# Dense stage of a mixture-of-experts chain: six groups of 512 rows instead of eight groups of 384

**Profile.** One profiled execution on the slowest core, in us unless ns is written; L12 is line 12 of the kernel. 1 busy time (PEld: TensorE's weight loads), 2 busy tenths in 40 slices (PEclk: granted clock), 3 DMA queues, 4 the chain that ended last, 5 costly groups with the idle time before them and its releaser, 6 DMA issues.

```text
span 992.9 us, 15493 instructions
## 1 busy us (share of the span) xinstructions
PE 924.4 (93%) x5986; PEld 882.4 (89%) x5986; DVE 559.9 (56%) x960; ACT 375.7 (38%) x538; POOL 184.4 (19%) x207
## 2 busy tenths in 40 slices
PE   2589999999958999999999999999999999999996
PEld 0467978888847999999998999999999999999995
DVE  5998787746554665666644444454454444545442
ACT  7998897846343444544431010101101010011101
POOL 5335253532851311100000010000101010010101
PEclk9799999999958999999999999999999999999998
DMA  9996964330368877766421010000001010000000
GB/s 174 129 185 93 131 115 66 41 58 1 129 215 288 282 254 237 228 199 212 138 70 52 1 48 1 27 23 24 25 1 48 1 40 9 25 24 1 24 2 24
DMA packets 201782, 90.57 MB, mean 91 GB/s; under 512 B 150479, under 2 KB 196831, under 8 KB 201700
## 3 DMA queue, kind: packets, MB, share of 16 engines
q1 hardware_dynamic: 188772, 62.92, 28.6%
q0 software_dynamic: 4288, 14.18, 4.1%
q10 hardware_dynamic: 8640, 12.39, 3.7%
HBM read 69.72 MB, written 19.72 MB: 90 GB/s over the span
## 4 chain that ended last, share of the span: by engine, by line
PE 84%; ACT 4%; DMA 3%; issue 3%; DVE 3%; SPq 2%; POOL 1%; POOLq 0%; ACTq 0%; DVEq 0%
PE psum L2083 30%; PE psum L2095 15%; PE psum L2034 10%; PE psum L2047 10%; PE psum L1786 4%; PE psum L1795 4%; PE psum L1776 2%; PE psum L1831 2%; PE psum L1812 2%; PE psum L1834 2%; PE psum L1765 1%; PE psum L1767 1%; ACT L1386 1%; PE psum L2004 1%; DMA group_work<-x_scratch,sorted_id 1%
## 5 line engine op out<-in xcount | busy, mean ns | idle before, releaser
L2083 PE MATMUL psum<-xT_parts,w_parts 128*128 128x384 f32 x1728 | 318.5, 337 | 1.6 <-issue 1.6
L2083 PEld LDWEIGHTS psum<-xT_parts,w_parts 128*128 128x128 f32 x1728 | 303.9, 188 | 1.9 <-issue 1.9
L1368 DVE TENSOR_TENSOR group_work<-group_work,psum 128x384 f32<-128x384 f32 x96 | 53.3, 555 | 235.0 <-ACT group_work L1743 234.9
L1743 ACT ACTIVATE group_work<-psum 128x384 f32<-128x384 f32 x96 | 47.2, 491 | 364.3 <-PE psum L2083 359.6
L2095 PE MATMUL psum<-w_parts,act_parts 128*128 128x384 f32 x864 | 168.0, 338 | 1.7 <-DVE act_parts L1375 1.7
L2095 PEld LDWEIGHTS psum<-w_parts,act_parts 128*128 128x128 f32 x864 | 152.4, 188 | 4.4 <-DVE act_parts L1375 4.4
L638 POOL DMA_INDIRECT out<-group_work,sorted_id x24 | 23.4, 977 | 535.2 <-ACT group_work L1750 530.4
L2034 PE MATMUL psum<-xT_parts,expert_parts 128*128 128x400 f32 x576 | 120.1, 354 | 0.0
L2047 PE MATMUL psum<-act_parts,expert_parts 128*128 128x400 f32 x576 | 115.8, 346 | 0.0
L2034 PEld LDWEIGHTS psum<-xT_parts,expert_parts 128*128 128x128 f32 x576 | 106.5, 193 | 0.2
L2047 PEld LDWEIGHTS psum<-act_parts,expert_parts 128*128 128x128 f32 x576 | 105.9, 190 | 0.2
(11 more groups left out here) (201 smaller groups left out, 1054.4 us busy)
## 6 DMA issues: line engine op xcount, KB each, us to landing
group_work<-in_w SPq DMA_DIRECT2D x128, 192.0 KB, 3.4
yT_scratch<-group_work ACTq DMA_DIRECT2D x8, 600.0 KB, 6.0
arena<-in_q SPq DMA_DIRECT2D x24, 192.0 KB, 4.2
arena<-in_k SPq DMA_DIRECT2D x24, 192.0 KB, 4.1
arena<-in_v SPq DMA_DIRECT2D x24, 192.0 KB, 4.1
x_scratch<-x_all SPq DMA_DIRECT2D x24, 192.0 KB, 1.9
group_work<-yT_scratch SPq DMA_DIRECT2D x8, 576.0 KB, 3.8
xs_scratch<-group_work POOLq DMA_DIRECT2D x7, 576.0 KB, 4.8
```

Source lines behind the costliest of these rows:

```text
L1368: link(nc.vector.tensor_tensor(sig[:, w % 2, :], sig[:, w % 2, :], psum[:, w % 2, 0:GW], ALU.mult))
L2083: last = nc.tensor.matmul(psum[:, b, 0:GW], wt[:, i, k, f * P:(f + 1) * P], x_p[:, j, g % 2, k, 0:GW], start=(k == n == 0), stop=(k == KC ...
```

**Timings so far.**

| | value |
|---|---|
| time, median of 3 | 992.68 us (992.22 to 993.64) |
| time of the profiled execution | 994.66 us |
| its span | 992.9 us |
| TensorE busy | 924.4 us, 93% of the span |
| VectorE, ScalarE, GpSimd busy | 559.9, 375.7, 184.4 us |
| mean granted TensorE clock | 0.976 of full speed |
| gate and value matmuls (L2083) | 1728, 30% of the chain that ended last |
| output matmuls (L2095) | 864, 15% of that chain |

**Computes.**

```python
def _moe2_ref(x, w_gate, w_val, w_out) -> np.ndarray:
    g = x @ w_gate                            # 3072 x 384 @ 384 x 1536
    silu = g * (1.0 / (1.0 + np.exp(-g)))
    val = x @ w_val
    return (silu * val @ w_out).astype(np.float32)   # 3072 x 1536 @ 1536 x 384

def reference(**kwargs):
    attn_out = _attn_ref(**attn_kwargs)
    B, H, S, D = attn_out.shape               # 4, 8, 768, 48
    x = np.ascontiguousarray(attn_out.transpose(0, 2, 1, 3)).reshape(B * S, H * D)
    x = _moe_ref(x=x, **moe_kwargs)
    return _moe2_ref(x=x, **moe2_kwargs)
```

**Patch.** The dense stage works in `ND` = 6 groups of `TD` = 4 tiles, so `WD` = 512 rows. The matmuls of gate and value, the sigmoid and the VectorE operations have 512 columns instead of 384. The output matmuls keep their shape; a group has four output tiles in four PSUM banks instead of three. The dense stage gets buffers of its own (`xd`, `yT_in`, `sig`, `osb`, `act_d`), laid over the memory that held the experts' rows, weights and columns. Expert groups beyond the eighth (there are none with these inputs: 576 matmuls of L2034 are eight groups of 72) always use row buffer 1.

```diff
@@ -48,6 +48,9 @@
     GW = TG * P
     EXTRA = 16
     GE = GW + EXTRA
+    TD = 4
+    ND = NT // TD
+    WD = TD * P
@@ -201,21 +204,39 @@
-        work = ph("group_work", [P, RAW * PIECE + 2 * TG * DM + KC * GW + 2 * KC * GE + 2 * GW + 2 * DPIECE])
...
-        yT_in = carve(KC, GW)
-        x_sort = yT_in.rearrange("p k n -> p (k n)").rearrange("p (i d) -> p i d", i=TG)
...
-        sig = carve(2, GW)
...
+        w_raw = st_sb("expert_raw", [P, RAW, PIECE])
+        x_p_0 = st_sb("xT_parts_0", [P, 2, KC, GE], F32R)
+        xg_0 = st_sb("x_rows_0", [P, TG, DM])
+        x_sort = st_sb("x_rows_sorted", [P, TG, DM])
+        xg_1 = st_sb("x_rows_1", [P, TG, DM])
+        y_sb = st_sb("y_columns", [P, 2, KC, GE])
+        xg_last = st_sb("x_last_rows", [P, 2, GW])
+        we_p = st_sb("expert_parts", [P, SLOTS, 2, PIECE], F32R)
+        x_p_1 = st_sb("xT_parts_1", [P, 2, KC, GE], F32R)
+        act_p = st_sb("act_parts", [P, 2, 2, GE], F32R)
...
+        stage.close()
+
+        ph("gap_0", [P, RAW * PIECE])
+        xd_0 = ph("dense_xT_parts_0", [P, 2, KC, WD], F32R)
+        yT_in = ph("dense_yT", [P, KC, WD])
+        ph("gap_1", [P, 2 * KC * GE + 2 * TG * DM - 3 * KC * WD])
+        sig = ph("dense_act", [P, 2, WD])
+        ph("gap_2", [P, TG * DM - 2 * WD])
+        osb = ph("dense_out", [P, 2, TD, DM])
+        ph("gap_3", [P, 2 * KC * GE + 2 * GW - 2 * TD * DM])
+        xd_1 = ph("dense_xT_parts_1", [P, 2, KC, WD], F32R)
+        act_d = ph("dense_act_parts", [P, 2, 2, WD], F32R)
...
@@ -836,12 +864,13 @@
             sp.wait_ge(s_yst, needed)
-            sp.dma_start(yT_in, yT_dram[:, 0:GW].rearrange("(k p) n -> p k n", p=P)).then_inc(s_gl0, 16)
+            sp.wait_ge(s_xTp, KC * (NG - 1))
+            sp.dma_start(yT_in[:], yT_dram[:, 0:WD].rearrange("(k p) n -> p k n", p=P)).then_inc(s_gl0, 16)
@@ -1354,26 +1383,26 @@
-            for g in range(NG):
+            for g in range(ND):
                 for f in range(FFC):
                     w = g * FFC + f
 
                     dve.wait_ge(s_sig, w + 1)
-                    link(nc.vector.tensor_tensor(sig[:, w % 2, :], sig[:, w % 2, :], psum[:, w % 2, 0:GW], ALU.mult))
+                    link(nc.vector.tensor_tensor(sig[:, w % 2, :], sig[:, w % 2, :], psum[:, w % 2, :], ALU.mult))
...
-                    high, low = act_p[:, 0, w % 2, 0:GW], act_p[:, 1, w % 2, 0:GW]
+                    high, low = act_d[:, 0, w % 2], act_d[:, 1, w % 2]
@@ -1733,20 +1762,20 @@
-                for i in range(TG):
-                    act_e.wait_ge(s_ot, g * TG + i + 1)
+                for i in range(TD):
+                    act_e.wait_ge(s_ot, g * TD + i + 1)
                     nc.scalar.activation(osb[:, g % 2, i, :], psum[:, 4 + i, 0:DM], ACT.Copy).then_inc(s_ob, 1)
@@ -2080,30 +2109,30 @@
-                            last = nc.tensor.matmul(psum[:, b, 0:GW], wt[:, i, k, f * P:(f + 1) * P],
-                                                    x_p[:, j, g % 2, k, 0:GW], start=(k == n == 0),
+                            last = nc.tensor.matmul(psum[:, b, :], wt[:, i, k, f * P:(f + 1) * P],
+                                                    xd[g % 2][:, j, k], start=(k == n == 0),
                                                     stop=(k == KC - 1 and n == len(PRODUCTS) - 1))
...
-                for i in range(TG):
+                for i in range(TD):
                     if f == 0 and g > 0:
-                        pe.wait_ge(s_ob, (g - 1) * TG + i + 1)
+                        pe.wait_ge(s_ob, (g - 1) * TD + i + 1)
...
-            for w in range(NG * FFC + 1):
+            for w in range(ND * FFC + 1):
                 g, f = divmod(w, FFC)
-                if w < NG * FFC:
+                if w < ND * FFC:
                     gv(w)
                 if w >= 1:
                     dn(w - 1)
```

More of the change, by code:

```diff
@@ L200, in build, with st_sb @@
         phase.close()
-        work = ph("group_work", [P, RAW * PIECE + 2 * TG * DM + KC * GW + 2 * KC * GE + 2 * GW + 2 * DPIECE])
-        carve = carver(work)
-        w_raw = carve(RAW, PIECE)
-        xg = carve(2, TG, DM)
-        yT_in = carve(KC, GW)
-        x_sort = yT_in.rearrange("p k n -> p (k n)").rearrange("p (i d) -> p i d", i=TG)
-        y_sb = carve(2, KC, GE)
-        osb = y_sb.rearrange("p a k n -> p a (k n)")[:, :, 0:TG * DM].rearrange("p a (i d) -> p a i d", i=TG)
-        sig = carve(2, GW)
[L213 to L218, removed]
+        stage = ExitStack()
+        def st_sb(name, shape, dt=F32):
+            return stage.enter_context(nc.sbuf_tensor(name, shape, dt))
+        w_raw = st_sb("expert_raw", [P, RAW, PIECE])
[8 more added lines that the diff above has]
+        act_p = st_sb("act_parts", [P, 2, 2, GE], F32R)
+        x_p = (x_p_0, x_p_1)
+        xg = (xg_0[:], xg_1[:])
+        stage.close()
[9 more added lines that the diff above has]
+        act_d = ph("dense_act_parts", [P, 2, 2, WD], F32R)
+        ph("gap_4", [P, SLOTS * 2 * PIECE + 2 * KC * GE + 4 * GE - 2 * KC * WD - 4 * WD])
+        xd = (xd_0, xd_1)
+        raw = ph("dense_weights_raw", [P, 2, DPIECE])
         w_p = ph("w_parts", [P, 2, 3 * KC * FF], F32R)
@@ L375, in x_slot, with rows_loaded @@
             return t % 2 if t < NG else 1
+        def rows_loaded(t):
+            return 32 * ((t + 1) // 2 if t < NG else NG // 2 + t - NG + 1)
         def prepared_ahead(w):
@@ L382, in down_done @@
             if f == FFC - 1:
-                eng.wait_ge(s_ot, TG * (g + 1))
+                eng.wait_ge(s_ot, TD * (g + 1))
             else:
@@ L390, in x_tile @@
         def x_tile(slot, i):
-            return xg[:, slot, i] if i < TG else xg_last[:, slot]
+            return xg[slot][:, i] if i < TG else xg_last[:, slot]
         w1_v = w1.rearrange("e (k p) f -> p e k f", p=P)
@@ L618, in _ @@
                         pool.wait_ge(s_xf[i], 16)
-                    pool.dma_start(xs_dram[0:GW, :].rearrange("(i p) d -> p i d", p=P), xg[:, 0]).then_inc(s_xs0, 16)
+                    pool.dma_start(xs_dram[0:GW, :].rearrange("(i p) d -> p i d", p=P), xg[0]).then_inc(s_xs0, 16)
                     pool.wait_ge(s_x3, 16)
@@ L626, in _ @@
             link(nc.gpsimd.memset(begin[:], 0.0))
-            link(nc.gpsimd.tensor_scalar(begin[:, 0:MG], tab[0:1, 1, 0:MG], float(GW), 16.0, ALU.is_lt, ALU.mult))
+            link(nc.gpsimd.tensor_scalar(begin[:, 0:MG], tab[0:1, 1, 0:MG], float(WD), 16.0, ALU.is_lt, ALU.mult))
             half = 8
@@ L632, in _ @@
             nc.gpsimd.tensor_copy(tab[0:1, 3, 0:1], begin[:, 0:1]).then_inc(s_need, 1)
-            for g in range(NG):
-                for i in range(TG):
-                    t = g * TG + i
+            for g in range(ND):
+                for i in range(TD):
+                    t = g * TD + i
                     pool.wait_ge(s_ob, t + 1)
@@ L800, in load_rows @@
                 first = sp.value_load(tab[0:1, 1, t:t + 1], min_val=0, max_val=TOK)
-                if t >= 2:
+                slot = x_slot(t)
+                if t >= NG:
+                    sp.wait_ge(s_xTp, KC * t)
+                    sp.wait_ge(s_xl[slot], rows_loaded(t) - 32)
+                elif t >= 2:
                     sp.wait_ge(s_xTp, KC * (t - 1))
[L804 to L807, removed]
+                    after(sp, s_xl[slot], rows_loaded(t - 2))
+                sp.dma_start(xg[slot], xs_dram[ds(first, GW), :].rearrange("(i p) d -> p i d", p=P)
+                             ).then_inc(s_xl[slot], 16)
+                sp.dma_start(xg_last[0:EXTRA, slot], xs_dram[ds(first + GW, EXTRA), :]).then_inc(s_xl[slot], 16)
             def load_group(t):
@@ L843, in load_group_yT @@
                 sp.wait_ge(s_gT, KC * g)
-                sp.dma_start(yT_in, yT_dram[:, g * GW:(g + 1) * GW].rearrange("(k p) n -> p k n", p=P)
+                sp.dma_start(yT_in[:], yT_dram[:, g * WD:(g + 1) * WD].rearrange("(k p) n -> p k n", p=P)
                              ).then_inc(s_gl, 16)
@@ L852, in _ @@
             sp.sem_inc(s_yall, 1)
-            for g in range(1, NG):
+            for g in range(1, ND):
                 load_group_yT(g)
             for i in range(2):
-                sp.wait_ge(s_out[i], 16 * TG * (NG // 2))
+                sp.wait_ge(s_out[i], 16 * TD * (ND // 2))
         @block.vector
@@ L1301, in x_evac @@
                         dve.wait_ge(s_h, FC * (t - 1))
-                high, low = x_p[:, 0, x_slot(t), k], x_p[:, 1, x_slot(t), k]
+                high, low = x_p[x_slot(t)][:, 0, k], x_p[x_slot(t)][:, 1, k]
                 if t > 0:
@@ L1356, in split @@
                         dve.wait_ge(s_gv, FFC * (g - 1))
-                high, low = x_p[:, 0, g % 2, k, 0:GW], x_p[:, 1, g % 2, k, 0:GW]
+                high, low = xd[g % 2][:, 0, k], xd[g % 2][:, 1, k]
                 link(nc.vector.tensor_copy(high, yT_in[:, k]))
@@ L1367, in _ @@
                     dve.wait_ge(s_sig, w + 1)
```

(36 more changed lines are left out.)

**After the run.** New time over old: 0.9974, so close to no change.

| | before | after |
|---|---|---|
| time, median of 20 runs each | 992.57 us (991.0 to 995.14) | 990.31 us (987.51 to 993.34) |
| ratio, 95% interval | | 0.9974 (0.9965 to 0.9983) |
| time of the profiled execution | 994.66 us | 991.06 us |
| its span | 992.9 us | 989.3 us |
| start of the first gate and value matmul | 525.94 us | 523.10 us |

The change makes the kernel 0.26% faster, 0.17% to 0.35%; the forecast was 0.6%, with a range that ended 0.3 us short of the measured time.

What follows compares the result with a forecast made beforehand. The prediction took TensorE as busy nearly all the time at full granted clock in the dense stage. Its terms, -5.8 - 1.5 - 0.5 + 1.9 = -5.9 us, gave 986.8 us, range 984.0 to 990.0.

Steps and rivals of the forecast that it cites:

- gate and value with output matmuls, at their steady pace: Dense stage: 1728 matmuls at 175.5 ns become 1296 at 229.5 ns, 5.8 us less; 864 output matmuls unchanged.
- waits at the borders between groups: Dense stage: 0.22 us at each of seven borders vanishes, as longer matmuls hide copy, sigmoid and VectorE; 1.5 us less.
- start of the stage: Dense stage's first step: its wait goes too, perhaps 0.5 us less.
- end of the stage: After the last matmuls: exposed sigmoid and VectorE about 0.6 us more, four scatters instead of three at 1.27 us; 1.9 us more.
- The rival named in the prediction: Dense stage: matmul time grows wholly with columns, 235 ns; borders keep waits, end costs 1.9 us: 994.9 us; slower given 0.04.

**Why the kernel gained less than half of what was predicted.**

The dense stage was forecast to save 5.9 us; the medians moved by 2.3 us and the ratio by 0.26%. Four terms made the sum. They are judged here by the traces of the kernel before and of the changed kernel, the latter once with a fall of the clock at the start of the stage and once without.

| term | predicted | without the fall | with it |
|---|---|---|---|
| gate and value with output matmuls, at their steady pace | -5.8 us | -0.6 us | -0.6 us |
| waits at the borders between groups | -1.5 us | -1.7 us | -1.7 us |
| start of the stage | -0.5 us | -0.8 us | +0.7 us |
| end of the stage | +1.9 us | +0.8 us | +0.8 us |
| sum | -5.9 us | -2.3 us | -0.8 us |

**The main cause is the mis-sized first term: a matmul has hardly any fixed cost that wider operands could save.** The prediction compared the experts' matmuls of 400 columns (182 ns) with the dense stage's of 384 (176 ns), took the 6 to 7 ns between them as 0.4 ns a column, concluded that 15 of the 176 ns are fixed, and put a matmul of 512 columns at 228 to 231 ns. It measured 233 ns: 3.3 ns more than the 229.5 of the sum, on 1296 matmuls 4.3 us. A kernel whose six groups streamed 512, 448, 384, 320, 256 and 192 columns measured 232.8, 203.6, 176.1, 147.2, 118.9 and 110.6 ns: 0.445 ns a column and 5 ns fixed, down to 256 columns. So 432 matmuls fewer save 432 x 5 ns = 2.2 us, not 5.8.

The extrapolation was eight times as long as its base: an error of 0.04 ns a column over 128 columns is 5 ns on each of 1296 matmuls, 6.6 us. And the base didn't give the 15 ns: 6 to 7 ns over 16 columns are 0.375 to 0.44 ns a column, 8 to 32 ns fixed and 224 to 232 ns at 512 columns. The trace before also had a second pace for 384 columns, 174.4 ns in the odd groups, by which the difference is nearer to 8 ns.

The same term put the output matmuls at no change ("stay as they are"). They kept their number and shape, but nine took 1.577 us before and twelve take 2.113 us, 175.2 and 176.1 ns each, which on 864 is 0.8 us more. Gate and value alone went from 303.0 to 301.7 us, 1.3 us less.

The Trainium skill, "TensorE: Matmul & The Clock Gate", section "Back-to-back issue gap", gives N / 2.4 + 2.5 ns for the distance between isolated matmuls of N columns at full clock. By it an estimate for 512 columns is 216 ns; the trace has 233 ns, so the slope doesn't agree here, while its small fixed part is nearer to the measured 5 ns than the prediction's 15 ns was.

**The place of the buffers took back most of the rest of that term.** A step is the 18 gate and value matmuls of one block and the output matmuls behind them. The change also gave the dense stage buffers of its own, in other places. With these new buffers and eight groups of 384 rows a step takes 4.75 us in every group; in the kernel before it was 4.747 us in even groups, counted from 0, and 4.72 us in odd ones. 96 x 4.75 = 456.0 us against 96 x 4.7335 = 454.4 us before: 1.6 us. Six groups of 512 rows are 72 steps of 6.303 us, 453.8 us. That is 2.2 us less than eight groups in the new buffers, as 432 x 5 ns says, but only 0.6 us less than before. The pace was measured at 384 rows, with eight groups in one trace of the new buffers and two of the old. Which address or distance between rows does it, and why, was not tried. The whole kernel with eight groups in the new buffers had a ratio of 1.0013 (0.9998 to 1.0028), which agrees but proves nothing by itself.

**The borders were right.** The prediction said that at a border the chain of copy, sigmoid and VectorE is longer than the 18 matmuls that hide it, and that longer matmuls would hide it. The seven borders cost 0.22 to 0.30 us each before, 1.7 us in all, and much the same with the new buffers and 384 rows (0.24 us each); with 512 rows all five cost nothing. With six groups whose gate and value matmuls alone were narrowed, to 448 columns (3.66 us for 18) in the second group and to 384 (3.17 us) in the third, the border waits came back, at 0.3 and 0.9 us, while the chain that they hide took 3.75 us there. So the mechanism is shown. In its detail, at one border of the kernel before, the first output matmul started 0.19 us late, behind VectorE's last operation, and the second another 0.11 us late; the load of its stationary operand, VectorE's result, had not been able to start ahead.

**The start was right in one execution and wrong in the other.** The wait for the first activation fell away: the first 36 matmuls and the nine or twelve output matmuls behind them took 8.94 us before, 1.0 us above their steady pace, and 10.72 us after, 0.2 us above. But in one of three traces with this start TensorE's idle time of 1.9 us between the experts and the dense stage was followed by a granted clock of 0.50, the 1.2 GHz level, and the same work took 12.27 us, 1.8 us above the pace. The three traces with eight groups had 1.6 to 1.8 us of idle time there and no fall, but the longest, 2.0 us in the kernel with the six widths, had none either, so the idle time alone doesn't decide. The prediction had not asked for the clock at this place. That the throttle follows from what the engine did before agrees with the Trainium skill, "TensorE: Matmul & The Clock Gate", section "What's actually happening", which adds that where the work falls in a free-running observation decides; the two traces with the same idle time and another clock fit that. How often the fall happens is not known from three traces.

**The end was sized rightly but counted on another base.** From the end of the last gate and value matmul to the end of the span it took 12.93 us before and 14.79 or 14.82 us after, 1.9 us more, as said: 0.56 us by longer sigmoid and VectorE operations and 1.27 us by a fourth scatter. But the first term counts all output matmuls, also those of the last two blocks. They lie behind that point, where other work hides them, and grew from 18 to 24 matmuls, 1.07 us that the stretch ahead of it no longer holds. What the end adds to the sum is 1.9 - 1.07 = 0.8 us.

**The rival named in the prediction was half right.** It said that the matmul's whole time grows with its columns, 235 ns. That is nearly what was measured, 233 ns. It was wrong on the borders, whose waits it kept: they gave 1.7 us, and so the kernel still came out faster.

Without the fall of the clock the terms add up to -2.3 us, as the medians have it. With the fall it is -0.8 us, so the traces do not explain all of the 2.3 us if the fall is frequent. What is ahead of the dense stage differs by 2.1 us between two executions of the same kernel, and an effect of the change there is neither shown nor excluded.

**What to carry to other kernels.**

Before you count on wider matmuls, read the cost of one at two widths that lie as far apart as the change, from a stream that is never interrupted; two neighbouring widths can't give the fixed part. A border between groups is free once the matmuls that hide it take longer than the chain behind it, here 4.19 us against 3.75. In a stage where TensorE is always busy a wider tile gives mostly what its borders cost (here 1.7 us), and it pays for that at the end, where more work is exposed. Count each stretch once: if all matmuls are in one term, the end may only hold what goes beyond them.

**What the runs showed of the hardware that was not expected.**

- A stream of float32r matmuls with its own weight load each, at a granted clock of 1.00, costs 5 ns and 0.445 ns a column between 256 and 512 columns; at 192 columns it is 110.6 ns, where the line would give 90, and the attention's 128-column matmuls follow each other by 111 ns.
- The same matmul of 384 columns took 174.4 or 176.1 ns by the buffer that it streamed from: 3.14 us for 18 in the odd groups and 3.17 us in the even ones, in both traces of the kernel before, and 3.16 to 3.17 us in all groups with other buffers.
- A matmul whose stationary operand comes late costs more than the wait: the first started 0.19 us late, and the next followed it by 0.29 us instead of 0.175.
- An idle time of 1.9 us at the same place was followed by the 1.2 GHz level in one execution and by full clock in two.
